# First mixture of experts: the last three tiles' rows reach the first expert by products with a table of slots instead of scatter and load

## The chip, the cores and the metric

One core of one Trainium2 chip runs the whole program in one launch. The metric is the device time of that launch in microseconds (us), the median of several runs. TensorE is called PE here, VectorE DVE, ScalarE ACT, GpSimd POOL, and SyncE (which only issues DMAs) SP.

## The reference, cut to what matters

The program computes attention over 2 batches of 8 heads (1152 keys, 576 pooled queries, head size 64), gives its output (N = 1152 tokens of 512 numbers) to a first mixture of 8 experts, and the result of that to a second one. The change lies in the first mixture. Each token goes to its best expert, if that expert still has one of its 288 slots free; the token's gate weight scales it:

```python
for i in range(N):
    e = expert_idx[i]
    if counts[e] < capacity:          # capacity = 288
        disp[e, counts[e]] = x[i]; pos[i] = counts[e]; counts[e] += 1; keep[i] = True
h = np.maximum(np.einsum('ecd,edf->ecf', disp, w1), 0.0)   # w1: 512 x 1024 for each expert
y = np.einsum('ecf,efd->ecd', h, w2)                       # w2: 1024 x 512
for i in range(N):
    if keep[i]: out[i] = gate_w[i] * y[expert_idx[i], pos[i]]
```

The second mixture sends all 1152 tokens through all 8 experts. It takes the longest part of the time (from about 512 us to the end) and isn't touched.

## The kernel before, in words

Each engine has its own list of instructions, written out by hand, and waits on semaphores. float32 operands of the large products are split into a high part (rounded, `hi`) and a rest (`lo`), so that three fast products (hi*hi, hi*lo, lo*hi) stand for one. ACT makes every high part and DVE (for activations) or POOL (for weights) every low part.

The tokens of attention lie in tile `x`: 10 row tiles, five for each batch (`QT` = 5; the fifth has 64 rows). Routing is done in three groups, `GROUPS`: tiles 0 to 4 (the first batch, done long before attention ends), tiles 5 and 6, and tiles 7 to 9, which come last. For each group DVE works out the expert, the slot and the gate weight of each row, ACT (for groups 1 and 2, `scale_rows`) multiplies the rows by the gate weight, and POOL scatters them by an indirect DMA, one for each tile (`scatter_rows`, L583), into `slots_in` in HBM, a zeroed list of 8 x 288 slots. When all ten scatters have landed, expert 0's 288 rows are loaded back in four column blocks (`drow[0]`, L431 on SP's queue and L869 on ACT's) and expert 1's in one piece (`drow[1]`, L808 on ACT's queue).

PE then runs `expert1(0)`: `turn_rows(0, c)` (L1554) transposes the column blocks c = 0 to 3 into four PSUM banks; ACT and DVE take each out as hi and lo (`dt_evac`; ACT at L691, DVE at L1178); `hidden` (L1565) multiplies with w1, first the blocks f = 0 to 3 of the hidden units, column block by column block, then f = 4 to 7; each f waits for the evacuation of f-4 (`h_evac`, ACT L817, DVE L1184). `project_t` (L1582) multiplies with w2; half way through its first column it transposes expert 1's second column block (`turn_rows(1, 1)`), which waits until ACT and DVE have evacuated that expert's first one.

Weights come in four DMAs of 1 MB for each expert, all on SP's queue: w1 in halves (L391), w2 in halves (L395). Each half of `raw` is loaded again when the low parts made from it are done (`lo_done`). ACT splits w1 and w2 in eight pieces each (`hi_w1`, `hi_w2`), POOL makes the rests (`lo_w1` L567, `lo_w2` L572). In `expert1(0)` ACT's list alternates: `h_evac` of expert 0's block f, then `hi_w1(1, f)`, for f = 0 to 7, and then `dt_evac(1, 0)`; `hi_w1(1, 0)` needs the first half of expert 1's w1. SP's list in this place is: second half of expert 0's w1, two blocks of `drow[0]`, second half of expert 0's w2 (it waits until a block of `drow[0]` has landed), and then the first half of expert 1's w1.

Of the kernel before, what the change touches and what calls it, by code (L numbers as in the profile page):

```python
# [13 lines left out]
def build_attention_moe_moe(nc, q, k, v, moe_w_gate, moe_w1, moe_w2, moe2_w_gate, moe2_w1, moe2_w2, out, CAP):  # L14
# [6 lines left out]
    G = B * NH  # L21
# [35 lines left out]
    with ctx:  # L57
# [3 lines left out]
        def sem(name):  # L61
            return ctx.enter_context(nc.semaphore(name))
# [33 lines left out]
        dts = [acts[:, HB + HD + i * DC * CAP:HB + HD + (i + 1) * DC * CAP].rearrange("p (c n) -> p c n", c=DC)  # L96
               for i in (0, 1)]
        GW = [2 * P, 2 * P + QL]
        PTB = 2 * KJ * sum(GW)
# [19 lines left out]
        lt = small[0:2 * LO, 0:N]  # L119
        assert N <= S  # L120

        HN, QN, UF = N // 2, N // 4, FF // 4
# [75 lines left out]
        BTURN2 = RING[2]  # L198
        GROUPS = [(0, QT), (QT, QT + 2), (QT + 2, RT)]

        consts = sem("consts")
# [78 lines left out]
        sk_step = sem("sk_step")  # L280
        acc_scaled = sem("acc_scaled")
        rw1_loaded = sem("rw1_loaded")
        rw2_loaded = sem("rw2_loaded")
# [79 lines left out]
        def _(sp):  # L363
# [64 lines left out]

            sp.wait_ge(scattered, 16 * RT)
            for c in (1, 3):  # L430
                sp.dma_start(drow[0][:, :, c * P:(c + 1) * P],  # L431
                             slots_in[0:CAP, c * P:(c + 1) * P].rearrange("(t p) d -> p t d", p=SR))\
                  .then_inc(d0_loaded[c], 16)
            sp.wait_ge(d0_loaded[3], 16)
            load_w2(0, 0, 1)

            def load_expert(moe, ex, n, parts=range(4)):
# [43 lines left out]
        def _(pool):  # L481
# [130 lines left out]
            values_hi(G - 1, 1)  # L612
            values_lo(G - 1, 1)
            scatter_rows(1, *GROUPS[1])
            scatter_rows(2, *GROUPS[2])
            for f in range(FC):
                lo_w1(0, f)
# [71 lines left out]
        def _(act):  # L689
# [60 lines left out]
            def scale_rows(group):  # L750
                act.wait_ge(gate_done, group + 1)
                act.wait_ge(x_done, G + group - 1)
                for n in range(*GROUPS[group]):
                    t = n - QT
                    part = x[0:qw(t), t, DM:2 * DM]
                    nc.scalar.activation(part, part, ACT.Copy, scale=gate[0:qw(t), n:n + 1]).then_inc(scaled_act, 1)

            def hi_w1(n, f):

# [32 lines left out]
            evac_ot(G - 1, 1)  # L792
            scale_rows(1)
            exp_gate(2)
            scale_rows(2)

# [4 lines left out]

            for f in range(FC):
                hi_w1(0, f)
# [62 lines left out]

            act.wait_ge(scattered, 16 * RT)
            for c in (0, 2):
                act.dma_start(drow[0][:, :, c * P:(c + 1) * P],  # L869
                              slots_in[0:CAP, c * P:(c + 1) * P].rearrange("(t p) d -> p t d", p=SR))\  # L870
                   .then_inc(d0_loaded[c], 16)
            load_rows(1)
            for c in range(DC):
# [90 lines left out]
        def _(dve):  # L964
# [147 lines left out]

            def expert_starts():
                dve.wait_ge(tot_ready, 1)
                rstep(nc.vector.tensor_scalar_min(held[:, :], psum[:, BTOT, 0:E], float(CAP)))
                rstep(nc.vector.tensor_tensor(tmp[:, 0:E, :], tri[:, :, :],
                                              held[:, :].unsqueeze(1).broadcast_to([P, E, E]), ALU.mult))
# [41 lines left out]
            for b, bank in ((1, BTURN), (2, BTURN2)):  # L1159
# [12 lines left out]
                scatter_index(b)  # L1172
            expert_starts()
            owner_index()

# [34 lines left out]
            for c in range(DC):  # L1210
                dt_evac(0, c)
            for e in range(E):
                expert1(e)
# [181 lines left out]
        def _(pe):  # L1395
# [148 lines left out]
            totals()  # L1544

            def turn_rows(e, c):
                if e == 0:
                    pe.wait_ge(d0_loaded[c], 16)
                else:
                    if c == 0:  # L1550
                        pe.wait_ge(d_loaded, 16 * e)
                    pe.wait_ge(dt_done, DC * e + c)
# [249 lines left out]
```

## Time and profile before

| what | value |
|---|---|
| median of 3 runs | 1286.75 us (1286.26 to 1286.86) |
| the profiled execution | 1286.11 us, its span 1284.3 us |
| mean granted TensorE clock | 0.991 of full speed |
| PE busy | 1249.0 us, 97% of the span |
| chain of work that ended last | 93% PE, 3% DVE, 2% ACT |
| attention ends, first mixture starts on PE | 281.9 us, 291.9 us |
| first mixture ends, second starts | about 512 us |

The span runs from the first to the last instruction; the 1.8 us between it and the run's time lie outside. An idle stretch is given with the engine and line that released it. "Landing" of a DMA is when its semaphore rises, counted from its issue. In the view of stretches, PEclk is the granted clock (1.00 is 2.4 GHz, 0.50 is 1.2 GHz).

### The profile page before, as it was taken

To read this page: it belongs to the slowest core of one execution; us is meant where nothing else is said; L and a number is where in the kernel's file an instruction comes from. 1 tells how busy PE (TensorE), PEld (TensorE's weight loads), DVE (VectorE), ACT (ScalarE), POOL (GpSimd) and SP (SyncE) were. 2 spreads that over 40 slices of the span, in tenths; PEclk is the share of its full clock that TensorE was granted. 3 is DMA by queue.
4 is the path that set the end of the run, shared out by engine and by line. 5 is a ranking of instruction groups with operands and counts; after the bars stand their busy time and mean duration, and the time that the engine had idled before them with its cause. 6 is when DMAs were issued, how large, how long until landed. Compare 5 with 4: busy or idle time off the path is not lost.

```text
span 1284.3 us, 23005 instructions
## 1 busy us (share of the span) xinstructions
PE 1249.0 (97%) x8056; PEld 1168.6 (91%) x8056; DVE 712.1 (55%) x1760; ACT 550.1 (43%) x1220; POOL 641.1 (50%) x529
## 2 busy tenths in 40 slices
PE   7999999968999999899999999999999999999998
PEld 6999999968999999889989989988988998998996
DVE  7999999972222221676655534534544543543552
ACT  6888777764665543323223223322412412422320
POOL 6655557429888764525335335344443442533512
PEclk9999999998999999999999999999999999999999
DMA  4364433228676542111111112011111010110001
GB/s 126 111 189 142 142 99 126 84 97 261 160 162 210 185 157 66 33 33 38 63 33 57 43 33 65 33 33 65 33 39 59 33 65 33 33 65 33 33 0 68
DMA packets 72452, 107.26 MB, mean 84 GB/s; under 512 B 7206, under 2 KB 38758, under 8 KB 72384
## 3 DMA queue, kind: packets, MB, share of 16 engines
q1 hardware_dynamic: 67792, 97.29, 23.4%
q10 hardware_dynamic: 2816, 4.72, 2.2%
q0 software_dynamic: 1776, 4.37, 0.9%
q8 instruction: 39, 0.64, 0.2%
q14 instruction: 29, 0.24, 0.1%
HBM read 94.92 MB, written 11.81 MB: 83 GB/s over the span
## 4 chain that ended last, share of the span: by engine, by line
PE 93%; DVE 3%; ACT 2%; issue 1%; DMA 1%; POOLq 0%; DVEq 0%; ACTq 0%
PE psum L1655 31%; PE psum L1699 26%; PE psum L1582 8%; PE psum L1565 7%; PE psum L1417 6%; PE psum L1427 6%; PE psum L1442 5%; PE psum L1644 2%; PE psum L1460 1%; ACT wsplit L691 1%; PE psum L1554 1%; DVE raw L976 1%; DVE acts L985 1%; ACT acts L691 0%; DVE x L1277 0%
## 5 line engine op out<-in xcount | busy, mean ns | idle before, releaser
L1655 PE MATMUL psum<-wsplit,acts 128*128 128x512 f32 x1728 | 396.8, 390 | 0.0
L1655 PEld LDWEIGHTS psum<-wsplit,acts 128*128 128x128 f32 x1728 | 322.9, 188 | 66.2
L1699 PE MATMUL psum<-acts,wsplit 128*128 128x288 f32 x1800 | 260.8, 295 | 0.0
L1699 PEld LDWEIGHTS psum<-acts,wsplit 128*128 128x128 f32 x1800 | 247.3, 188 | 1.2
L648 POOL TENSOR_TENSOR wsplit<-raw,wsplit 128x512 fp32r<-128x512 f32 x64 | 85.9, 1364 | 301.8 <-ACT wsplit L691 301.8
L1381 DVE SCALAR_TENSOR_TENSOR x<-psum,eqr,x 128x512 f32<-128x512 f32 x126 | 94.6, 751 | 234.1 <-PE psum L1655 234.1
L638 POOL TENSOR_TENSOR wsplit<-raw,wsplit 128x512 fp32r<-128x512 f32 x109 | 137.9, 1307 | 143.0 <-ACT wsplit L691 143.0
L930 ACT ACTIVATE acts<-psum 128x288 fp32r<-128x288 f32 x240 | 92.2, 410 | 193.4 <-DVE psum L1347 118.3
L691 ACT ACTIVATE acts<-psum 128x384 fp32r<-128x384 f32 (+2 forms) x304 | 120.2, 448 | 116.0 <-PE psum L1582 56.0
L691 ACT ACTIVATE wsplit<-raw 128x512 fp32r<-128x512 f32 x301 | 169.6, 622 | 0.1
L937 ACT ACTIVATE raw<-psum 128x288 f32<-128x288 f32 x60 | 24.4, 407 | 298.4 <-PE psum L1699 298.4
L985 DVE TENSOR_TENSOR acts<-psum,acts 128x384 fp32r<-128x384 f32 (+1 forms) x240 | 122.5, 512 | 8.2 <-ACT acts L691 6.1
L1331 DVE SCALAR_TENSOR_TENSOR acts<-psum,acts 128x288 fp32r<-128x288 f32 x240 | 103.7, 453 | 35.9 <-ACT acts L930 28.6
L1699 PE MATMUL psum<-wsplit 128*128 128x288 f32 x720 | 115.0, 295 | 0.0
L1417 PE MATMUL psum<-wsplit,acts 128*128 128x384 f32 x480 | 105.3, 355 | 7.2 <-DVE acts L1139 7.2
L1582 PE MATMUL psum<-acts,wsplit 128*128 128x288 f32 x768 | 109.2, 298 | 0.0
L1565 PE MATMUL psum<-acts,wsplit 128*128 128x288 f32 x768 | 107.0, 300 | 0.8 <-DVE acts L1178 0.6
L1565 PEld LDWEIGHTS psum<-acts,wsplit 128*128 128x128 f32 x768 | 105.3, 192 | 1.3 <-POOL wsplit L567 0.9
L1582 PEld LDWEIGHTS psum<-acts,wsplit 128*128 128x128 f32 x768 | 103.2, 188 | 0.0
L1699 PEld LDWEIGHTS psum<-wsplit 128*128 128x128 f32 x720 | 102.2, 188 | 0.0
L572 POOL TENSOR_TENSOR wsplit<-raw,wsplit 128x512 fp32r<-128x512 f32 x64 | 80.5, 1297 | 34.7 <-ACT wsplit L691 34.7
L1442 PE MATMUL psum<-acts,wsplit 128*128 128x256 f32 (+1 forms) x576 | 90.7, 297 | 0.8 <-DVE acts L985 0.8
(168 smaller groups left out, 1476.4 us busy)
## 6 DMA issues: line engine op xcount, KB each, us to landing
raw<-in_moe_w_dram SPq DMA_DIRECT2D x32, 1024.0 KB, 5.5
raw<-in_moe_w_dram SPq DMA_DIRECT2D x64, 512.0 KB, 4.3
raw<-in_k_dram SPq DMA_DIRECT2D x15, 576.0 KB, 3.7
raw<-in_q_dram SPq DMA_DIRECT2D x15, 576.0 KB
raw<-in_v_dram SPq DMA_DIRECT2D x16, 288.0 KB
slots_in<-zero SPq DMA_DIRECT2D x3, 1536.0 KB, 8.7
x<-slots_in ACTq DMA_DIRECT2D x7, 576.0 KB, 6.7
out_dram<-zero SPq DMA_DIRECT2D x3, 768.0 KB, 6.6
```

The source lines that it names most:

```text
L638: pool.tensor_tensor(w1f[1][:, x, :, :], src, w1f[0][:, x, :, :].bitcast(F32), ALU.subtract).then_inc(w1_lo, 1)
L691: nc.scalar.activation(out, in_, ACT.Copy).then_inc(s, 1)
L930: nc.scalar.activation(to, psum[:, bank, 0:QN], ACT.Relu).then_inc(h2_hi, 1)
L985: nc.vector.tensor_tensor(pts[r][1][:, js, col:col + qw(t)], psum[:, BPT + m % TBANKS, 0:CH].rearrange("p (j n) -> p j n", j=JC)[:, :, 0:q ...
L1331: nc.vector.scalar_tensor_tensor(hs[1][:, l, cols], psum[:, bank, 0:QN], 0.0, hs[0][:, l, cols].bitcast(F32), ALU.max, ALU.subtract).then_ ...
L1381: nc.vector.scalar_tensor_tensor(acc[:, n, :], psum[:, PB[i], :], pr[:, n, bass.ds(e, 1)], acc[:, n, :], ALU.mult, ALU.add).then_inc(y2_do ...
L1417: last = mm(psum[:, s_bank(t, c), 0:CH], qs[u][i][:, t * P:(t + 1) * P], ksp[u][:, c * CH:(c + 1) * CH], start=(i == 0), stop=(i == 1))
L1442: last = mm(psum[:, BPV, 0:GW[r]], vsp[v % 2][:, j, :], pts[r][i][:, j, :], start=(n == 0), stop=(n == VSTEPS - 1))
L1565: last = mm(psum[:, f % HBANKS, 0:w], w1s[a][:, c, f * P:(f + 1) * P], src[z][:, c, cols], start=(c == 0 and (a, z) == (0, 0)), stop=(c == ...
L1582: last = mm(psum[:, BY + (DC * e + c) % 3, 0:CAP], w2s[a][:, f, c * P:(c + 1) * P], hd[z][:, f, :], start=(i == 0), stop=(i == 3 * FC - 1))
L1655: last = mm(psum[:, bank, :], hs[a][:, l, tile * P:(tile + 1) * P], w2f[z][:, l, :], start=(l == 0 and (a, z) == (0, 0)), stop=(l == LF - ...
L1699: last = mm(psum[:, bank, 0:QN], w1f[a][:, x, cc, i * P:(i + 1) * P], src(z, cc), start=(not adds and cc == 0 and (a, z) == (0, 0)), stop= ...
```

## The change

The rows of tiles 7 to 9 (group 2) no longer have to go through HBM to reach expert 0. POOL writes the numbers 0 to 287 to a tile (`slotid`); DVE compares them with each row's slot, which gives for each of the three tiles a table `hot` (rows x 288) with a one where a row has that slot of expert 0 (`late_hot`). ACT scales the rows and makes their high parts (`scale_late_rows`), DVE the low parts (`late_rows_lo`). PE multiplies both parts with the table (`place_late`), 24 products of 128x288 in all, into the four banks in which expert 0's columns are gathered; the eight of the last tile stand in pairs ahead of each column block's turn. `turn_rows(0, c)` is now an ordinary product with the identity that is added to the bank. `drow[0]` therefore waits for the scatters of groups 0 and 1 alone, and its four blocks all go on SP's queue. The scatters of group 2 are still done, for the other experts, but POOL waits for all of `drow[0]` first and has four `lo_w1` ahead of them. `drow[1]` is now loaded by SP, after all the scatters, and stands ahead of expert 1's first weights. Three of expert 0's w1 splits move ahead on ACT, and DVE's `expert_starts` and `owner_index` move behind the first expert's column evacuations.

```diff
@@ sync
-            sp.wait_ge(scattered, 16 * RT)
-            for c in (1, 3):
+            sp.wait_ge(scattered, 16 * GROUPS[1][1])
+            for c in range(DC):
                 sp.dma_start(drow[0][:, :, c * P:(c + 1) * P],
                              slots_in[0:CAP, c * P:(c + 1) * P].rearrange("(t p) d -> p t d", p=SR))\
                   .then_inc(d0_loaded[c], 16)
             sp.wait_ge(d0_loaded[3], 16)
+            sp.wait_ge(gate_done, 3)
             load_w2(0, 0, 1)
+            sp.wait_ge(scattered, 16 * RT)
+            sp.wait_ge(late_lo, LT)
+            sp.dma_start(drow[1], slots_in[CAP:2 * CAP, :].rearrange("(t p) d -> p t d", p=SR)).then_inc(d_loaded, 16)
@@ gpsimd
+            pool.wait_ge(pt_ready, SCH * G)
+            pool.iota(slotid, pattern=[[1, CAP]], base=0, channel_multiplier=0,
+                      allow_small_or_imprecise_dtypes=True).then_inc(slotid_done, 1)
             scatter_rows(1, *GROUPS[1])
+            for f in range(HBANKS):
+                lo_w1(0, f)
+            for c in range(DC):
+                pool.wait_ge(d0_loaded[c], 16)
             scatter_rows(2, *GROUPS[2])
-            for f in range(FC):
+            for f in range(HBANKS, FC):
                 lo_w1(0, f)
@@ scalar
+            def scale_late_rows():
+                act.wait_ge(gate_done, 3)
+                act.wait_ge(x_done, G + 1)
+                for i, n in enumerate(range(*GROUPS[2])):
+                    t = n - QT
+                    part = x[0:qw(t), t, DM:2 * DM]
+                    nc.scalar.activation(part, part, ACT.Copy, scale=gate[0:qw(t), n:n + 1]).then_inc(scaled_act, 1)
+                    act.wait_ge(scaled_act, t + 1)
+                    split_hi(xg[0][0:qw(t), i, :], part, late_hi)
...
             scale_rows(1)
+            for f in range(LT):
+                hi_w1(0, f)
             exp_gate(2)
-            scale_rows(2)
+            scale_late_rows()
...
-            for f in range(FC):
+            for f in range(LT, FC):
                 hi_w1(0, f)
...
-            act.wait_ge(scattered, 16 * RT)
-            for c in (0, 2):
-                act.dma_start(drow[0][:, :, c * P:(c + 1) * P],
-                              slots_in[0:CAP, c * P:(c + 1) * P].rearrange("(t p) d -> p t d", p=SR))\
-                   .then_inc(d0_loaded[c], 16)
-            load_rows(1)
@@ vector
+            def late_hot():
+                ts = tiles(2)
+                rstep(nc.vector.scalar_tensor_tensor(base[:, ts], drop[:, ts], float(E * CAP), pos[:, ts],
+                                                     ALU.mult, ALU.add))
+                dve.wait_ge(slotid_done, 1)
+                for i, n in enumerate(range(*GROUPS[2])):
+                    w = qw(n - QT)
+                    nc.vector.tensor_scalar(hot[0:w, i, :], slotid[0:w, :], base[0:w, n:n + 1], None,
+                                            ALU.is_equal).then_inc(hot_done, 1)
+
+            def late_rows_lo():
+                for i, n in enumerate(range(*GROUPS[2])):
+                    w, t = qw(n - QT), n - QT
+                    dve.wait_ge(late_hi, i + 1)
+                    nc.vector.tensor_tensor(xg[1][0:w, i, :], x[0:w, t, DM:2 * DM], xg[0][0:w, i, :].bitcast(F32),
+                                            ALU.subtract).then_inc(late_lo, 1)
...
-            expert_starts()
-            owner_index()
+            late_hot()
+            experts_held()
+            late_rows_lo()
...
             for c in range(DC):
                 dt_evac(0, c)
+            expert_starts()
+            owner_index()
@@ tensor
+            def place_late(i, c):
+                n = GROUPS[2][0] + i
+                w = qw(n - QT)
+                pe.wait_ge(hot_done, i + 1)
+                pe.wait_ge(late_lo, i + 1)
+                for a in (0, 1):
+                    mm(psum[:, dt_bank(0, c), 0:CAP], xg[a][0:w, i, c * P:(c + 1) * P], hot[0:w, i, :],
+                       start=(i == 0 and a == 0), stop=False)
+
+            pe.wait_ge(pos_read, 3)
+            for i in range(LT - 1):
+                for c in range(DC):
+                    place_late(i, c)
+
             def turn_rows(e, c):
                 if e == 0:
+                    place_late(LT - 1, c)
                     pe.wait_ge(d0_loaded[c], 16)
+                    for t in range(ST):
+                        last = mm(psum[:, dt_bank(0, c), t * SR:(t + 1) * SR], drow[0][:, t, c * P:(c + 1) * P],
+                                  ident[0:SR, 0:SR], start=False, stop=(t == ST - 1))
+                    last.then_inc(dt_ready, 1)
+                    return
```

On SP the place is the one behind attention's loads. Before (`x<-slots_in` is `drow[0]`; L391 is w1, L395 w2; the last row is expert 1's w1):

```order
L391 DMA raw<-in_moe_w_dram 128x4x512 [waits pt_ready]
L391 DMA raw<-in_moe_w_dram 128x4x512 [waits misc_ready,vs_done]
L431 DMA x<-slots_in 96x3x128 [waits scattered]
L431 DMA x<-slots_in 96x3x128
L395 DMA raw<-in_moe_w_dram 128x4x512 [waits d0_loaded3]
L391 DMA raw<-in_moe_w_dram 128x4x512 [waits lo_done] x2
```

In the change (L401 is w1, L405 w2, and 96x3x512 is `drow[1]`):

```order
L401 DMA raw<-in_moe_w_dram 128x4x512 [waits pt_ready]
L401 DMA raw<-in_moe_w_dram 128x4x512 [waits misc_ready,vs_done]
L441 DMA x<-slots_in 96x3x128 [waits scattered]
L441 DMA x<-slots_in 96x3x128 x3
L405 DMA raw<-in_moe_w_dram 128x4x512 [waits gate_done,d0_loaded3]
L449 DMA x<-slots_in 96x3x512 [waits late_lo,scattered]
L401 DMA raw<-in_moe_w_dram 128x4x512 [waits lo_done] x2
```

All four blocks of `drow[0]` stand here now, and `drow[1]`, which waits for the last scatter, stands ahead of expert 1's w1.

On POOL the place is the one behind attention. Before (the scatters of groups 1 and 2, then the low parts of expert 0's w1 and w2):

```order
L583 DMA slots_in<-x,sidx 2304x512 [waits scaled_act,idx_done]
L583 DMA slots_in<-x,sidx 2304x512 [waits scaled_act]
L583 DMA slots_in<-x,sidx 2304x512 [waits scaled_act,idx_done]
L583 DMA slots_in<-x,sidx 2304x512 [waits scaled_act] x2
L567 TENSOR_TENSOR wsplit<-raw,wsplit 128x4x128 [waits hi_done] x8
```

In the change:

```order
L629 IOTA small 128x288 [waits pt_ready]
L597 DMA slots_in<-x,sidx 2304x512 [waits scaled_act,idx_done]
L597 DMA slots_in<-x,sidx 2304x512 [waits scaled_act]
L581 TENSOR_TENSOR wsplit<-raw,wsplit 128x4x128 [waits hi_done] x4
L597 DMA slots_in<-x,sidx 2304x512 [waits d0_loaded3,idx_done,d0_loaded2,scaled_act,d0_loaded1,d0_loaded0]
L597 DMA slots_in<-x,sidx 2304x512 [waits scaled_act] x2
L581 TENSOR_TENSOR wsplit<-raw,wsplit 128x4x128 [waits hi_done] x4
```

Four low parts of w1 and the wait for all of `drow[0]` now stand ahead of the last three scatters.

## Rows read from the trace of the kernel before

**Rows 1.** The page: the chain that ended last, by engine.
```profile
PE 93%; DVE 3%; ACT 2%; issue 1%; DMA 1%; POOLq 0%; DVEq 0%; ACTq 0%
```

**Rows 2.** Timeline of PE, 281 to 345: start, length, work, idle before and releaser.
```profile
291.93 1.22 PE L1554 MATMUL psum<-ident,x 96*128 96x96 f32 x6 [10.00 <-DMA x<-slots_in]
293.75 3.22 PE L1565 MATMUL psum<-acts,wsplit 128*128 128x288 f32 x12 [0.60 <-DVE acts L1178]
...
303.75 6.66 PE L1565 MATMUL psum<-acts,wsplit 128*128 128x288 f32 x48 [0.17 <-DVE acts L1184]
```

**Rows 3.** Stretches of all engines: PE, PEld, DVE, ACT, POOL busy, PEclk, DMA share, GB/s.
```profile
282.50:283.00 0.50, 0.00 (x0) 0.00 (x0) 0.43 (x4) 0.50 (x2) 0.00 (x0) 0.60 0.98 369
...
299.60:299.80 0.20, 0.20 (x3) 0.20 (x2) 0.00 (x0) 0.00 (x0) 0.20 (x2) 0.82 1.15 430
```

**Rows 4.** The chain that ended last, 266 to 345: start, length, what.
```profile
300.82 2.08 ACT wsplit L691 x4
...
312.60 0.44 PE psum L1554 x3
```

**Rows 5.** Timeline of ACT, 268 to 345.
```profile
281.26 0.22 ACT L748 ACTIVATE ex<-tmp 128x24 f32<-128x24 f32 x1 [1.79 <-DVE tmp L1104]
282.23 1.94 ACT L756 ACTIVATE x<-x,st 128x512 f32<-128x512 f32 x3 [0.74 <-DVE st L1111]
284.08 4.77 ACT L691 ACTIVATE wsplit<-raw 128x512 fp32r<-128x512 f32 x9
...
303.09 0.62 ACT L691 ACTIVATE wsplit<-raw 128x512 fp32r<-128x512 f32 x1
...
311.40 0.46 ACT L691 ACTIVATE acts<-psum 128x288 fp32r<-128x288 f32 x1
```

**Rows 6.** The page: the group of DVE subtractions of 128x384 and 128x192.
```profile
L985 DVE TENSOR_TENSOR acts<-psum,acts 128x384 fp32r<-128x384 f32 (+1 forms) x240 | 122.5, 512 | 8.2 <-ACT acts L691 6.1
```

**Rows 7.** Groups of PE instructions, forms apart: the float32 product of 72 columns.
```profile
L1460 PE MATMUL psum<-raw 128*128 128x72 f32 x160 | 20.1, 271 | 0.5 <-ACT raw L720 0.5
```

**Rows 8.** Timeline of DVE, 268 to 345: last of routing, last of the owner index.
```profile
282.92 0.17 DVE L1099 SCALAR_TENSOR_TENSOR sidx<-st 128x3 uint32<-128x3 f32 x1
...
284.73 0.17 DVE L1127 SCALAR_TENSOR_TENSOR cidx<-st 128x10 uint32<-128x10 f32 x1
```

**Rows 9.** Timeline of POOL, 268 to 345.
```profile
281.02 0.97 POOL L583 DMA_INDIRECT slots_in<-x,sidx  x1 [0.30 <-issue]
283.85 0.97 POOL L583 DMA_INDIRECT slots_in<-x,sidx  x1 [1.86 <-ACT x L756]
...
286.40 0.91 POOL L583 DMA_INDIRECT slots_in<-x,sidx  x1 [0.30 <-issue]
287.33 9.85 POOL L567 TENSOR_TENSOR wsplit<-raw,wsplit 128x512 fp32r<-128x512 f32 x8
```

**Rows 10.** Timeline of SP, 230 to 330: DMA issues.
```profile
288.72 0.85 SPq L431 DMA_DIRECT2D x<-slots_in  x2
...
293.16 4.42 SPq L391 DMA_DIRECT2D raw<-in_moe_w_dram  x2
```

**Rows 11.** DMA queues, 281 to 284: packets, MB, share; q1 SP's, q0 POOL's.
```profile
q1 hardware_dynamic: 459, 0.94, 98.2%
q0 software_dynamic: 1, 0.00, 0.3%
```

**Rows 12.** DMA queues, 284 to 286.
```profile
q0 software_dynamic: 206, 0.71, 88.0%
q1 hardware_dynamic: 53, 0.08, 10.5%
```

**Rows 13.** DMA issues, 289 to 291: KB, median us to landing.
```profile
x<-slots_in SPq DMA_DIRECT2D x2, 144.0 KB, 3.2
```

**Rows 14.** DMA issues, 312 to 313: half of w1 with no other load in flight.
```profile
raw<-in_moe_w_dram SPq DMA_DIRECT2D x1, 1024.0 KB, 5.1
```

**Rows 15.** DMA issues, 293.16 to 293.5: expert 1's first half of w1.
```profile
raw<-in_moe_w_dram SPq DMA_DIRECT2D x1, 1024.0 KB, 9.7
```

More of the change, by code:

```diff
@@ L97, in build_attention_moe_moe @@
                for i in (0, 1)]
+        LT = 3
+        xg = [acts[:, HB + i * LT * DM:HB + (i + 1) * LT * DM].rearrange("p (t d) -> p t d", t=LT) for i in (0, 1)]
+        hot = acts[:, HB + 2 * LT * DM:HB + 2 * LT * DM + LT * CAP].rearrange("p (t n) -> p t n", t=LT)
+        assert 2 * LT * DM + LT * CAP <= HD
         GW = [2 * P, 2 * P + QL]
@@ L120, in build_attention_moe_moe @@
         assert N <= S
+        slotid = small[:, 0:CAP]
         HN, QN, UF = N // 2, N // 4, FF // 4
@@ L199, in build_attention_moe_moe @@
         GROUPS = [(0, QT), (QT, QT + 2), (QT + 2, RT)]
+        assert GROUPS[2][1] - GROUPS[2][0] == LT
         consts = sem("consts")
@@ L281, in build_attention_moe_moe @@
         acc_scaled = sem("acc_scaled")
+        slotid_done = sem("slotid_done")
+        hot_done = sem("hot_done")
+        late_hi = sem("late_hi")
+        late_lo = sem("late_lo")
         rw1_loaded = sem("rw1_loaded")
@@ L1111, in gate_weight, with experts_held, expert_starts @@
                 nc.vector.reciprocal(gate[:, ts], sume[:, ts]).then_inc(gate_done, 1)
-            def expert_starts():
+            def late_hot():
[13 more added lines that the diff above has]
+                                            ALU.subtract).then_inc(late_lo, 1)
+            def experts_held():
                 dve.wait_ge(tot_ready, 1)
                 rstep(nc.vector.tensor_scalar_min(held[:, :], psum[:, BTOT, 0:E], float(CAP)))
+            def expert_starts():
                 rstep(nc.vector.tensor_tensor(tmp[:, 0:E, :], tri[:, :, :],
```

## The prediction, made before the changed kernel ran

> **What bounds the kernel now.** I read the page's chain first: 93% of it is PE [rows 1], so in most of the program only PE's own work counts, and a change pays where PE waits. PE's timeline shows one such place at the head of the first mixture: it ran dry at 281.9 and waited 10.00 us for the first block of `drow[0]` [rows 2]. The stretches show what this wait also costs: the granted clock fell from 1.00 to 0.50 shortly after 282.5 and rose again just after 299.6 [rows 3]. At 0.50 twelve products took 3.22 us, later 48 took 6.66, 1.6 for twelve [rows 2]. The first 48 products (from 293.75 to 303.75) so took 10 us instead of about 6.4, and the transposes twice their time.
>
> The part that decides is the next one. From 300.4 on the chain leaves PE: it goes through ACT's four splits of w2 (300.82) and all that stands behind them in ACT's list, and comes back to PE only at 312.60, with `turn_rows(1, 1)` [rows 4]. ACT's row at 303.09 is `hi_w1(1, 0)`, the one at 311.40 `dt_evac(1, 0)` [rows 5]: 8.31 us without a pause for 8 splits, 7 evacuations and 2 clears. From 311.40 to PE's restart at 312.60 are 1.2 us more. I call 312.60 the gate. Behind it PE is bound by itself, so what the change is worth is how far the gate moves, whatever PE wins ahead of it.
>
> `hi_w1(1, 0)` needs expert 1's first half of w1. It was issued at 293.16 [rows 10] and landed 9.7 us later [rows 15], at 302.86, a quarter of a us before ACT used it. So before, PE, ACT and this load arrived at the same moment. The question is which is late after the change.
>
> **PE's part.** What goes: the wait for the scatters of group 2. What comes: 24 products of 128x288 and 12 ordinary float32 products in place of 12 transposes. ACT's path decides their start. Three `hi_w1` (0.53 each, nine took 4.77) fit in the 1.79 us that ACT idled before 281.26 [rows 5]. From 282.23 on ACT has for each of three tiles a scaling (0.65) and a split (0.62): 3.8 us, to 286.0 (before: 1.94). Then nine splits of weights at 0.53: 290.8. Only then may it evacuate the first block. DVE's tables: routing ends at 283.1 [rows 8]; one small step and three comparisons of 288 columns, each between 0.17 (its small steps) and 0.51 (a subtraction of 384 [rows 6]), taken at 0.35: 284.3, beside ACT. The subtractions of 512 (0.51 x 512/384 = 0.68) follow ACT's splits, the last to 286.7. PE starts at about 285.1, with the slow clock: sixteen products at 0.27 (3.22/12) to 289.4, two for the last tile 0.5, and the first block. A float32 product of 96 columns isn't in the trace; from below it costs a transpose (1.22/6 = 0.20 slow), from above, by columns from 72 (20.1/160 = 0.126 at full clock [rows 7]), 0.17 at full and 0.34 slow. I take the upper value, since the instruction is the same kind: 1.0 for three, 290.9; at most 0.07 x 12 = 0.8 us less in all. PE and ACT thus meet at 290.9, where the clock doesn't matter much. With evacuations of 0.41 and 0.47, `hidden` starts at about 292.2 (before 293.75). The clock rose 7.7 us after PE's restart at 291.93; the same from 285.1 is 292.8. So the next 24 products take 3.2, the two turns between them 0.8 each: the last block is ready at 297, ACT has its evacuation and four splits of w2 until 299.5 (its data: below), `h_evac` and DVE add 0.9, and PE comes to f = 4 at 300.3. Before it was 303.75: 3.4 us won. With the slow clock to the end of that stretch it would be 302.8, 1 us won. `expert_starts` and `owner_index` (283.1 to 284.9, 1.8 us [rows 8]) now lie on DVE between 297.9 and 299.7, about as `h_evac`'s high part ends: up to 0.2 us, off the gate. The numbers 0 to 287 on POOL are made while it idles.
>
> **The load's part.** Each step from rows:
> - Group 1's scatters were issued by 282.0 [rows 9], but between 281 and 284 the DMA engines moved one packet of POOL's queue q0 and 0.94 MB of SP's q1 [rows 11]; q0's data went from 284 on, 0.71 MB by 286 [rows 12]. Their 0.52 MB end at 285.5, landed at 285.7. That is not changed, and it is when SP may issue `drow[0]`.
> - Four issues on one queue at 0.43 apart (two took 0.85 [rows 10]): the last at 287.0, landed 3.2 later [rows 13], 290.2. PE doesn't need them sooner than that, except the first, which lands at 288.9.
> - SP then issues expert 0's second half of w2, at 290.2 (before 292.7); landed at 295.3 by 5.1 us [rows 14], ahead of ACT's need at 297.4.
> - POOL had waited for the same landing. Its scatters started 0.95 behind their release (283.85, against 282.9) and 1.28 apart [rows 9]: 291.1, 292.4, 293.7. After the last one (286.40 + 0.91) the landing took 1.41 until 288.72 [rows 9, 10]: so 296.0 at least. If q1's w2 holds them back as in rows 11, their 0.66 MB start at about 294.6 and, at 395 GB/s (0.79 MB in 2 us [rows 12]), take 1.7: landed 296.5. I take 296.4.
> - Only now `drow[1]` is issued, and 0.43 later expert 1's w1, at 296.8; before, it left at 293.16 [rows 10]. Alone it takes 5.1 [rows 14]: 301.9, the lower end. With `drow[1]`, 0.59 MB, ahead in the same queue: 1.5 more less the 0.43 of head start: 303.0. The upper end is 9.7, as before with 1 MB and more ahead: 306.5. I take 303.0, since only `drow[1]` is ahead.
>
> The rows show that q0 got nothing while q1 was full [rows 11]. The Trainium skill ("DMA: Bandwidth & Descriptors", section "Queues, rings and completion order") says that each DMA engine takes turns between its queues, a packet at a time. By that rule the scatters of group 2 would move beside w2 and land at 296.0, which makes the time 0.4 us less than mine; this trace doesn't agree with it.
>
> **The sum.** ACT comes to `hi_w1(1, 0)` at 299.5 + 0.3, waits until 303.0, and starts within 0.1 us of the 303.09 of before. Its list behind that is the same: 8.31 to `dt_evac(1, 0)`, 1.2 to the gate. `h_evac(7)` needs PE's f = 7: f = 5 waits for ACT's second evacuation, 303.0 + 0.5 + 0.9 = 304.4, then 3 x 1.6 = 309.2, needed at 310.6 (one evacuation and one split, 0.8, ahead of 311.40): covered. The gate lies at 312.55. PE's 3.4 us turn into a wait of 2.5 us in front of f = 5 and a longer one at the gate. Change: -0.05 us; bounds from the load -1.1 and +3.5. POOL's low parts: the scatters end at 294.6, twelve of 1.23 (9.85/8 [rows 9]) to 309.4, before 307.1; PE wants the last (`lo_w2(0, 7)`) behind the gate. Cover 3 us. `drow[1]` lands about 301, PE wants it at 309: covered, where before it was 13 us early. The profiled execution took 1286.11 (span 1284.3, 1.8 outside), 0.64 less than the median; with the sum 1286.05 for it and **1286.7** as a median.
>
> **Rivals.**
> 1. *The load comes early and PE's lead goes through.* For this `hi_w1(1, 0)` must find its data by 300.3 or so; then the gate moves by up to 3.4: 1283.3. For it: my steps of landings are medians of few, each could be 0.5 less. Against it: six steps in a row hang on each other, and the three scatters, 3.5 us of POOL, can't start before `drow[0]` has landed. It must save 2.7 us. I give 0.17.
> 2. *The clock falls in the new wait (slower).* PE idles from 301.9 to 304.4, in front of f = 5, and is then needed without pause. Before, it fell when PE had been idle from 281.9 to just after 282.5 and little busy ahead of that, and was back 7.7 us after the restart [rows 3]. If it falls at 304, f = 5 and 6 take 3.2 each to 310.8, f = 7 ends near 313.0 if the clock is back at 312; then 0.3 + 0.5 to `dt_evac(1, 0)` and 1.2: gate 315.0, 2.4 us late: 1289.2. With half of that stretch, 1 us late, 1287.8. It decides from a fall of more than about 3 us, since 1.3 us of cover lie at f = 7. The load late by 1 us, to 304, adds that 1 us: 1290.2. Chance 0.20 for a loss of 1 us or more, 0.10 for more than 2.6.
> 3. *`drow[1]` costs its successor nothing* (load at 301.9): 1285.7. Chance 0.15.
>
> The default of the clock is the slow one and activity releases it, says the Trainium skill ("TensorE: Matmul & The Clock Gate", section "What's actually happening"); rows 3 agree. By it an idle PE in front of f = 5 is exactly what speaks against this change, as in rival 2.
>
> **How the numbers follow.** The forecast (a change between -0.8 and +0.9) has 0.48, rival 3 0.15, rival 1 0.17, rival 2 0.20. Within 0.2% is 2.6 us, about what a measurement of this kernel can tell from no change: from 1284.2 to 1289.3. Faster has rival 1's 0.17; slower the 0.10 of rival 2; within it all the rest, 0.73. Of rival 1, which lies between 1283.2 and 1284.2, the range leaves out the lower part (0.07), of rival 2 the tail (0.10): 1283.6 to 1289.2.
>
> **What would show it.** Right: PE's first products at about 285, f = 4 near 300; ACT idle for some 3 us, released by a DMA, in front of `hi_w1(1, 0)` at about 303.0; PE idle in front of f = 5; the gate at 312.5; SP issuing `drow[1]` near 296.4. Step by step: last block of `drow[0]` landed near 290.2, POOL's late scatters from 291.1 on. Wrong: ACT's alternating stretch starting near 300 without a wait, or PE's clock at 0.50 again behind 303. From the gate to the end the time should be that of before within 0.3 us; if it is not, something that I took as covered isn't.

## The result, and the profile after

The changed kernel took 1298.74 us (median of 6 runs, 1296.11 to 1303.12) against 1286.61 for the kernel before on the same chip: a ratio of 1.0097, 95% interval 1.0084 to 1.0109. The forecast was 1286.7, with a chance of 0.10 for slower by over 0.2%. Its runs lie at two levels, three near 1296.2 and three between 1301.3 and 1303.1. The profiled one took 1296.2, span 1294.5, 10.2 more than the 1284.3 of before.

I went to the gate first, the restart of PE on `turn_rows(1, 1)`. It comes at 321.17, where before it was 312.60 [rows 4]: 8.6 of the 10.2 us are lost ahead of it. So the rows to read are those from 281 to 321. PE's timeline of the changed kernel (start, length, work, idle before and releaser):

```profile
288.48 4.96 PE L1601 MATMUL psum<-acts 128*128 128x288 f32 x18 [6.84 <-DVE acts L1154]
293.36 1.59 PE L1614 MATMUL psum<-ident,x 96*128 96x96 f32 x6
294.89 0.85 PE L1601 MATMUL psum<-acts 64*128 64x288 f32 x2
...
296.96 3.23 PE L1634 MATMUL psum<-acts,wsplit 128*128 128x288 f32 x12
...
303.71 0.91 PE L1614 MATMUL psum<-ident,x 96*128 96x96 f32 x6
304.40 3.43 PE L1634 MATMUL psum<-acts,wsplit 128*128 128x288 f32 x24
311.12 8.04 PE L1634 MATMUL psum<-acts,wsplit 128*128 128x288 f32 x48 [3.29 <-DVE acts L1231]
...
321.17 0.44 PE L1623 MATMUL psum<-ident,x 96*128 96x96 f32 x3
```

The late tiles' products start at 288.48 instead of 285.1, and f = 4 at 311.12, behind 3.29 us of idle time, instead of 300.3. DVE is named as the releaser both times. Its timeline at these two places:

```profile
281.19 0.18 DVE L1136 TENSOR_REDUCE st<-ex 128x3 f32<-128x24 f32 x1
281.40 4.01 DVE L1137 TENSOR_SCALAR st<-st 128x3 f32<-128x3 f32 x1
285.45 0.18 DVE L1138 RECIPROCAL st<-st 128x3 f32<-128x3 f32 x1
...
305.73 0.22 DVE L1164 TENSOR_REDUCE st<-tmp 128x8 f32<-128x64 f32 x1
305.98 1.01 DVE L1165 CAST starts<-st 128x8 uint32<-128x8 f32 x1
...
307.10 1.21 DVE L1169 TENSOR_TENSOR cnt<-oh,st 128x80 f32<-128x80 bf16 x1
...
308.62 0.85 DVE L1172 TENSOR_TENSOR st<-st 128x10 f32<-128x10 f32 x1
309.50 1.20 DVE L1173 SCALAR_TENSOR_TENSOR cidx<-st 128x10 uint32<-128x10 f32 x1
310.62 1.54 DVE L1231 SCALAR_TENSOR_TENSOR acts<-psum,acts 128x288 fp32r<-128x288 f32 x4
```

An addition to three numbers a partition takes 4.01 us. Nothing is waited for: the time is in the instruction's own length, so no list of waits shows it as one. POOL's timeline says what ran beside it:

```profile
281.68 3.70 POOL L581 TENSOR_TENSOR wsplit<-raw,wsplit 128x512 fp32r<-128x512 f32 x3
...
291.62 0.99 POOL L597 DMA_INDIRECT slots_in<-x,sidx  x1 [0.16 <-issue]
...
305.67 5.00 POOL L586 TENSOR_TENSOR wsplit<-raw,wsplit 128x512 fp32r<-128x512 f32 x4 [0.65 <-ACT wsplit L712]
```

The three `lo_w1` that the change moved ahead end at 285.38 and the addition at 285.41. The moved `expert_starts` and `owner_index` lie beside POOL's `lo_w2`: from the cast at 305.98 to 310.70 their steps take 4.7 us, and the row of DVE that PE waits for (L1231) starts 3.2 us after its input from ACT was done (307.45). I call these the first and the second hold-up.

ACT and SP, the engines of the prediction's load chain, in the same profile:

```profile
285.66 0.72 ACT L785 ACTIVATE x<-x,st 128x512 f32<-128x512 f32 x1 [4.50 <-DVE st L1138]
...
304.66 0.41 ACT L712 ACTIVATE acts<-psum 128x288 fp32r<-128x288 f32 x1 [2.51 <-PE psum L1614]
...
307.34 0.63 ACT L712 ACTIVATE wsplit<-raw 128x512 fp32r<-128x512 f32 x1
```

```profile
285.94 1.86 SPq L441 DMA_DIRECT2D x<-slots_in  x4
290.04 0.39 SPq L405 DMA_DIRECT2D raw<-in_moe_w_dram  x1
296.80 0.30 SPq L449 DMA_DIRECT2D x<-slots_in  x1
297.15 3.35 SPq L401 DMA_DIRECT2D raw<-in_moe_w_dram  x2
```

ACT's scaling is released by the held addition 3.4 us late, and `hi_w1(1, 0)` (307.34) has no wait in front: its load, issued at 297.15 and landed 7.1 us later, had been there since 304.3. The clock is the third thing to read. The stretch from 296 to 300:

```profile
296.00:300.00 4.00, 4.00 (x18) 3.84 (x17) 0.46 (x1) 0.41 (x1) 4.00 (x4) 0.50 0.57 130
```

PE had been busy without a gap since 288.48 and was still granted 0.50 (1.2 GHz); in the next us, 300 to 301, the mean is 0.70. I had the rise 7.7 us after the start of PE's work. And the clock fell once more while PE waited in front of f = 4:

```profile
310.00:311.00 1.00, 0.00 (x0) 0.00 (x0) 1.00 (x3) 1.00 (x2) 1.00 (x2) 0.92 0.02 8
311.00:312.00 1.00, 0.88 (x3) 0.88 (x4) 1.00 (x4) 0.47 (x1) 1.00 (x2) 0.50 0.61 45
```

### The profile page after: what moved, and what is told of

It reads as the page before. It is cut to its first block, busy times and chain, and to the rows that moved or that the text cites. A ratio compares the mean times of both kernels' runs of the same rounds, so it can differ in the third digit from the quotient of the medians.

```text
span 1294.5 us, 23106 instructions
## 1 busy us (share of the span) xinstructions
PE 1259.6 (97%) x8092; PEld 1177.3 (91%) x8092; DVE 721.6 (56%) x1767; ACT 552.8 (43%) x1223; POOL 641.7 (50%) x530
## 4 chain that ended last, share of the span: by engine, by line
PE 94%; DVE 4%; ACT 1%; issue 1%; DMA 0%; POOLq 0%; DVEq 0%
PE psum L1724 30%; PE psum L1768 26%; PE psum L1634 8%; PE psum L1651 8%; PE psum L1466 6%; PE psum L1476 6%; PE psum L1491 5%; PE psum L1713 2%; PE psum L1509 1%; PE psum L1623 1%; DVE raw L1003 1%; PE psum L1601 1%; DVE acts L1012 1%; ACT acts L712 0%; DVE x L1326 0%
```

## The experiments

Theory A: POOL's run of SBUF subtractions holds up DVE's small SBUF instructions, and both hold-ups come from it. Theory B: PE's own added work and its clock cost the time. All ratios are to the kernel before on the same chip.

**1. One hold-up or both taken out.** `e1_pool_waits` adds a wait on POOL, `e2_starts_back` puts two calls of DVE back ahead of the evacuations, `e3_both` does both.

```
 e1, e3      scatter_rows(1, *GROUPS[1])
            +pool.wait_ge(late_lo, LT)
             for f in range(HBANKS):
                 lo_w1(0, f)
 e2, e3      late_rows_lo()
            +expert_starts()
            +owner_index()
             def dt_evac(e, c): ...
```

> The change with one wait more: POOL makes expert 0's four early low parts of w1 only when DVE has the late rows' low parts (late_lo 3). Theory A (POOL's work on SBUF holds up DVE's small instructions, here and at the expert starts, and what PE loses with the clock follows from that): the 4.01 us instruction of the gate weights takes 0.3 at most, ACT scales the late rows from about 282.0 instead of 285.7, PE's first late products start near 285, the gate (the second turn of expert 1's rows, 321.2 in the change, 312.6 before) lies at 317 to 318.5, since the second hold-up stays; median 1292 to 1294.5. Theory B (PE's added products keep the clock at 0.50 until 300 and this alone is the loss): the clock rises near 300 as in the change, median above 1295.

> The change with expert_starts and owner_index back where they stood, ahead of the first expert's column evacuations on DVE. Theory A: the eight small instructions now take up to 1.2 us each beside POOL's low parts, but lie in DVE's idle time before 295.4; DVE's first low part of h_evac starts 0.4 us behind ACT's high part, PE's 3.29 us in front of f = 4 and the clock's fall there go; gate at 316 to 317.5, median 1290.5 to 1293. Theory B: no change at f = 4 beyond 1 us, median above 1294.5.

> Both edits together. Theory A: both hold-ups go; what is left is what the prediction summed, ACT waits for expert 1's w1 until about 303, gate at 312 to 313.5, median 1286 to 1288. Theory B: above 1292.

Measured were: e1 1302.47 us (ratio 1.0119, interval 1.0102 to 1.0136); e2 1289.61 (1.0022, 1.0012 to 1.0031); e3 1288.88 (1.0017, 1.0008 to 1.0027). The first hold-up went in e1: PE's late products start at 284.81. The median went the other way, and e1's DVE timeline says why:

```profile
298.42 17.28 DVE L1163 TENSOR_TENSOR tmp<-tri,st 128x64 f32<-128x64 f32 x1
315.73 0.22 DVE L1165 TENSOR_REDUCE st<-tmp 128x8 f32<-128x64 f32 x1
```

A product of 64 numbers, 0.2 us elsewhere, stood 17.28 us. POOL, in the same profile, worked from 295.94 to 315.6 without a pause:

```profile
295.94 5.04 POOL L581 TENSOR_TENSOR wsplit<-raw,wsplit 128x512 fp32r<-128x512 f32 x4
300.93 9.80 POOL L586 TENSOR_TENSOR wsplit<-raw,wsplit 128x512 fp32r<-128x512 f32 x8
310.69 4.91 POOL L581 TENSOR_TENSOR wsplit<-raw,wsplit 128x512 fp32r<-128x512 f32 x4
```

So e1's expectation missed: freeing DVE early let it meet POOL at another moment, where the second hold-up was nearly four times as long. Its median lies above 1295, as Theory B had it, but B's sign is absent: the clock rose at 289 and not near 300, and it fell only while PE waited for DVE.

In e2 the first hold-up is whole (4.01 us), and one instruction of the moved chain takes 1.32, beside a single `lo_w1`. Its median is below the expected 1290.5 to 1293. The gate of its profile (318.65) is above the expected one, but that profile is of the slowest of its ten runs (1294.05), in which the clock rose only at 304.6.

e3 missed narrowly (gate 314.06, median 1288.88 for 1286 to 1288). Its moved chain isn't free of POOL either: four steps are still held, among them

```profile
287.21 0.97 DVE L1166 CAST starts<-st 128x8 uint32<-128x8 f32 x1
...
290.70 1.20 DVE L1174 SCALAR_TENSOR_TENSOR cidx<-st 128x10 uint32<-128x10 f32 x1
```

but they lie where PE waits 0.54 us for DVE and no more. Together the two edits take back 9.9 of the 12.1 us of the change's median. e2's edit alone takes back 9.1; the 0.7 us between e2 and e3 isn't clear of noise, and e1's edit alone gave nothing back. So Theory A is shown for most of the loss, and it is the second hold-up that decides the median. Theory B is left with at most the rest.

**2. The hold-up put into the kernel before.** `e4_before_early_lo` is the kernel before, with three `lo_w1` between POOL's two groups of scatters and three `hi_w1` ahead on ACT, as in the change, and nothing else of it.

```
 scatter_rows(1, *GROUPS[1])
+for f in range(3):
+    lo_w1(0, f)
 scatter_rows(2, *GROUPS[2])
-for f in range(FC):
+for f in range(3, FC):
```

> The kernel before, with nothing of the new path, but three low parts of w1 on POOL ahead of group 2's scatters and three high parts ahead of the gate weights on ACT. Theory A: the same instruction of the gate weights takes about 4 us here too, ACT's scaling and the scatters come some 3 us later, PE restarts near 295 instead of 291.9; median 1288.5 to 1290.5. Theory B (nothing on POOL reaches DVE): the instruction takes 0.25, the scatters are late only by POOL's own order, 1.5 us at most; median within 1286.3 to 1288.

1290.75 us, ratio 1.0032 (1.0021 to 1.0044). DVE's gate addition, in this kernel L1114:

```profile
281.42 4.01 DVE L1114 TENSOR_SCALAR st<-st 128x3 f32<-128x3 f32 x1
```

It is the same 4.01 us without one product, table or moved load of the change. PE restarts at 295.39, as expected; the median is a little above the expected 1290.5. The gate stands at 315.71, 3.1 late. The span is 4.6 us longer, so 1.5 more are lost behind the gate; the next section comes back to them.

**3. What is held, and for how long.** `e6_no_eps` takes the held addition away; `e9_one_ahead` leaves one `lo_w1` of three ahead; `e8_change_again` is the change unchanged.

```
 e6          (group 2)
            -rstep(nc.vector.tensor_scalar_add(sume[:, ts], sume[:, ts], EPS))
 e9         -for f in range(HBANKS):
            +lo_w1(0, 0)
            +pool.wait_ge(late_lo, LT)
            +for f in range(1, HBANKS):
                 lo_w1(0, f)
```

> The changed kernel without the 1e-9 that group 2 (tiles 7 to 9) adds to its sum of gate exponentials; all else as in the change. Theory A (POOL's run of three operations holds DVE's instructions that read one SBUF operand with a scalar, and not every DVE instruction): the reciprocal that is now first passes, ACT's scaling of tile 7 starts near 282 instead of 285.66, and the hold falls on the next tensor_scalar of the slot chain, until about 285.4, with PE's late products at 287 to 288.5. Theory A2 (any DVE instruction that touches SBUF is held): the reciprocal is held to 285.4 and ACT's scaling still starts at 285.5 to 285.8. In either, the second hold-up (from 305 on) stays, so the median is 1294 to 1303.

> The changed kernel with one lo_w1 ahead instead of three: POOL then waits for DVE's late_lo before its other three early lo_w1. Theory A (a DVE instruction of the kinds that are held stands as long as POOL works without a pause): L1138's tensor_scalar_add takes about 1.6 us instead of 4.01 (three operations from 281.7 to 285.4 made 4.01, one ends near 282.9), ACT's scaling starts near 283.2, PE's late products near 286.0. Theory B (the hold is a fixed price of about 4 us that one POOL operation is enough for): 4.01 us as before, ACT's scaling at 285.7. The second hold-up stays in either, and by the run with the wait (17.28 us) it can be longer than in the change: median 1294 to 1303 in both.

> The changed kernel once more, unchanged, to see whether its runs near 1296 and near 1302 differ by the second hold-up of DVE. Theory A: a run near 1302 has one of DVE's instructions L1162 to L1173 held over several POOL instructions at a stretch (7 to 10 us) where the run at 1296.2 had four of about 1.2 us, and PE's f=4 comes at 315 to 318 instead of 311.1. Rival: those rows are the same, and the difference lies in the granted clock alone. A profile near 1296 shows neither.

In e6 (1297.96 us, ratio 1.0094, 1.0079 to 1.0109) DVE's next two instructions behind the sum are:

```profile
281.44 0.17 DVE L1139 RECIPROCAL st<-st 128x3 f32<-128x3 f32 x1
281.54 3.93 DVE L1112 TENSOR_SCALAR st<-st 128x3 f32<-128x3 f32 x1
```

The reciprocal passed and the hold fell on the next `tensor_scalar`, of the slot chain. It started ahead of POOL's run, as the held addition did in the change (281.40 against 281.68), so that I can't say whether a reciprocal started inside the run would pass. ACT started early, but PE needs the slots too. They were held once more, beside the fourth `lo_w1`, which POOL now ran at 286.18:

```profile
286.21 1.26 DVE L1143 SCALAR_TENSOR_TENSOR st<-st 128x3 f32<-128x3 f32 x1
```

So PE began at 289.38, later than the expected 287 to 288.5: no gain.

e9 has a hold for one operation, in its DVE timeline:

```profile
281.43 1.58 DVE L1139 TENSOR_SCALAR st<-st 128x3 f32<-128x3 f32 x1
...
299.85 16.20 DVE L1164 TENSOR_TENSOR tmp<-tri,st 128x64 f32<-128x64 f32 x1
```

1.58 for one operation and 4.01 for three: the hold ends with POOL's run, it isn't a fixed price. PE's late products came at 286.08, as expected (286.0). The second hold-up was long again (16.20) and the median 1302.6 (1.0122, 1.0106 to 1.0137), as e1's.

e8 gave 1299.62 (two runs, 1296.84 and 1302.39), but its profile was of the lower level, with DVE's rows where they are in the change, to 0.1 us. e1 and e9, whose hold lasted 16 to 17 us, stand at 1302.5 and 1302.6, where the change's upper runs are. That these runs have the long hold is therefore likely and not shown.

**4. What bounds the stage once DVE is free.** e3 still is 2 us slower than before. Its profile has a span of 1287.5, 3.2 longer: 1.5 of it at the gate (314.06) and 1.7 behind it. For the part at the gate, ACT's timeline of e3 has what the prediction named:

```profile
304.55 0.63 ACT L713 ACTIVATE wsplit<-raw 128x512 fp32r<-128x512 f32 x1 [1.80 <-DMA raw<-in_moe_w_dram]
```

`e5_w1_first` is e3 with expert 1's first half of w1 issued ahead of `drow[1]`; `e7_after_owner` is e5 with POOL's early `lo_w1` waiting for `cidx_done`; `e10_no_products` is e3 without the late products; `e11_both_again` is e3 unchanged.

```
 e5, e7     +sp.wait_ge(lo_done, WCH // 4)
            +load_w1(0, 1, 0)
             sp.wait_ge(scattered, 16 * RT)
 e7         -pool.wait_ge(late_lo, LT)
            +pool.wait_ge(cidx_done, 1)
 e10        -for a in (0, 1):
            -    mm(psum[:, dt_bank(0, c), 0:CAP], xg[a][...], hot[0:w, i, :], ...)
```

> The kernel of e3_both (both of DVE's hold-ups taken out), and SP issues the first half of the second expert's w1 ahead of the second list's drow loads instead of behind them. In e3_both ACT waited 1.80 us for that w1, at 304.55, and the gate (PE's turn_rows(1,1)) stood at 314.06. Load theory: ACT no longer waits in front of hi_w1(1,0), the gate comes at 310.0 to 312.3, and the median falls to 1284.5 to 1287. Rival (PE's own products and their clock bound the stage, the load only fills time that ACT had to spare): the gate stays at 313.5 to 314.5 and the median at 1288 to 1290. Second rival: the 144 KB loads now share the queue with w1 and land later, so PE waits for drow(1) and the median is above 1290.

> The kernel of e5_w1_first, with POOL's four early lo_w1 waiting until DVE has finished the owner index instead of only until it has finished the late slots. Theory A: the owner chain on DVE, about 1.0, 1.2, 0.9 and 1.2 us for its held instructions in e3_both, takes 0.2 each and ends 3 us earlier, so dt_evac of PE's late products is not late; POOL's lo_w1 and with it the scatters come 1 to 2 us later. Median 0 to 1 us below e5_w1_first. Rival: POOL's later lo_w1 holds up PE's hidden pass or the scatters, and the median is 0.5 to 2 us above e5_w1_first.

> The kernel of e3_both without the 24 products of the late tiles with the slot table (the late tiles' rows are left out of the first expert's input); POOL, DVE, ACT, SP and every load are as in e3_both. It prices PE's own added work. If that work bounds the stage (4.9 us of products at the lower clock, then 0.78 us in front of each column chunk): PE's first hidden product comes at 291 to 291.5, waits for lo_w1 and the landed rows as in e3_both, and the gate comes 1 to 3 us before e3_both's 314.06, median 1285.5 to 1287.5. If the load of the second expert's w1 (landed 304.5) bounds it: gate at 313.7 to 314.5, ACT still waits 1 to 2 us in front of hi_w1(1,0), median 1288 to 1290. PE idle from 281 to 290 can also keep the lower clock longer, as in the kernel before (up at 299.6): then 0 to 2 us slower than e3_both.

> The kernel of e3_both once more, unchanged, for the clock. In e5_w1_first and e7_after_owner PE's rows are the same to 0.1 us up to 289.2, yet the clock rose near 289 in one and near 300 in the other. If the rise hangs on the program, this profile shows it at 289.6, 292.9 and 296.1 as e3_both's did. If it falls differently from run to run of one program, it stands elsewhere by over 1 us, and the span differs from 1287.5 by 1 to 3 us with it.

| kernel | median us | ratio (95%) | PE starts | `hi_w1(1, 0)` | gate |
|---|---|---|---|---|---|
| e3_both | 1288.88 | 1.0017 (1.0008 to 1.0027) | 284.96 | 304.55 | 314.06 |
| e11_both_again | 1289.36 | 1.0016 (1.0005 to 1.0026) | 284.69 | 304.71 | 314.23 |
| e5_w1_first | 1289.42 | 1.0018 (1.0008 to 1.0028) | 284.65 | 302.34 | 313.20 |
| e7_after_owner | 1290.62 | 1.0031 (1.0019 to 1.0043) | 284.65 | 305.32 | 314.84 |
| e10_no_products | 1291.98 | 1.0032 (1.0020 to 1.0045) | 288.48 | 305.94 | 316.92 |

In e10, without the 24 products, the kernel isn't faster. PE waits instead for `drow[0]`, and ACT waits 4.51 us for the load, which left later, behind a `drow[1]` issued at 298.61 instead of 297.30; why the scatters ahead of it landed later isn't known. ACT was ready at 301.43, so even with e3's load it would have waited 3.1 us: where the load bounds, the products lie in time that it leaves free. The median of 1291.98 is above all three expectations, and the clock has a part in it. PE ran dry in front of f = 5, and the clock was at 0.50 from 306 to 312.5:

```profile
307.41 7.49 PE L1632 MATMUL psum<-acts,wsplit 128*128 128x288 f32 x36 [3.58 <-DVE acts L1234]
```

In e3 the same 36 products took 5.06. That is the prediction's rival 2, at the place that it named.

In e5 the wait in front of `hi_w1(1, 0)` went:

```profile
302.34 0.63 ACT L716 ACTIVATE wsplit<-raw 128x512 fp32r<-128x512 f32 x1
```

Here PE's chain sets the time, and of its start 7 us ahead of the kernel before only 0.75 us are left (302.34 against 303.09). The wait came back one load further, and SP shows why:

```profile
291.56 0.39 SPq L401 DMA_DIRECT2D raw<-in_moe_w_dram  x1
300.50 0.33 SPq L451 DMA_DIRECT2D x<-slots_in  x1
300.87 0.47 SPq L401 DMA_DIRECT2D raw<-in_moe_w_dram  x1
```

w1 left 6 us earlier than in e3, the late scatters landed at 300.50 instead of 297.30, and with them `drow[1]` and w1's second half, for which ACT waits at 308.01. The gate gained 0.9 us and the median nothing: the load theory's gate (310.0 to 312.3) was missed, because the transfer ahead of the scatters delayed them. From 293 to 296 SP's queue moved 536 packets and POOL's none.

e7's owner chain was undisturbed, as expected (the cast takes 0.17, the product of 80 numbers 0.24), but it isn't faster than e5; that its median is 1.2 higher isn't clear of noise. In the profiles the clock makes the difference and not DVE: ACT waits for no load at 305.32, PE's chain is that late. Up to 289.2 PE's rows of e5 and e7 are the same to 0.1 us, and e11 is e3 once more. Granted clock (last but two of the row) from 289 to 291 in e3 and then in e11:

```profile
289.00:291.00 2.00, 2.00 (x12) 1.52 (x11) 1.90 (x4) 2.00 (x5) 2.00 (x3) 0.90 0.50 148
```

```profile
289.00:291.00 2.00, 2.00 (x8) 1.64 (x8) 1.90 (x4) 1.47 (x3) 2.00 (x3) 0.50 0.51 151
```

This is one program, with 12 products against 8 in the same 2 us. e11 stayed at 0.50 to about 297; e3 fell back to 0.50 from 292.9 to 296.1. e5 was at 1.00 in this stretch (and at 0.50 from 292.6 to 295.7), e7 at 0.50. The gates of e3 and e11 are 0.17 apart all the same, since ACT waits for w1 in both, and their spans are both 1287.5, where 1 to 3 us of difference were expected. So ahead of the gate the moment of the rise costs time only where the load doesn't bound, as in e7. Theory B keeps that much: PE's chain with its clock is a second bound, close behind the load.

## Why the prediction was wrong

**The step that failed** is that DVE's small steps were taken at their lengths of before, while POOL was given work beside them. It stands in two places. The one that costs most is "`expert_starts` and `owner_index` ... up to 0.2 us, off the gate". I took 1.8 us from [rows 8], where POOL ran no subtraction beside them; beside `lo_w2` they took 5.2 in the profile (305.48 to 310.70), and about 18 in e1 and e9. Taking that out is worth 9.1 us in the medians (1298.74 with it, 1289.61 without). The other is "Three `hi_w1` ... fit in the 1.79 us that ACT idled" together with "routing ends at 283.1": I costed ACT's part of the move and never what POOL's three `lo_w1` do to DVE. This first hold-up is 3.76 us more for one instruction (4.01 against 0.25), and ACT and PE start 3.4 us later than predicted. What it costs by itself is shown in e4 (3.9 us in the median); in the change, taking it out gained nothing alone (e1) and 0.7 us on top of the other (e3 against e2). None of the three rivals had this mechanism. The slower one had a fall of the clock as its cause; in the change the clock fell as a consequence of the hold-up.

**The gate.** "8.31 us ... and 1.2 more" was right wherever nothing stopped ACT and PE in between: from `hi_w1(1, 0)` to the gate are 9.51 us before, 9.51 in e2 and e3, and 9.52 in e4, e7 and e11. It was longer in e5 (10.86, the wait for the next load) and in e10 (10.98, the clock). In the change it is 13.8 (307.34 to 321.17): 3.2 more from the second hold-up and the rest from the clock, which fell while PE waited for it, so that 48 products took 8.04 instead of 6.66. The fall in a wait was rival 2, but in front of f = 4 and not 5, and in a wait for DVE.

**The load's part** held: scatters from 291.62 (predicted 291.1), second half of w2 issued at 290.04 (290.2), `drow[1]` at 296.80 (296.4), w1 at 297.15 (296.8). It landed at 304.3 instead of 303.0: it took 7.1 us and not 6.2, so that term was 0.9 short, and its issue was 0.35 late. It bound nothing in the change, because ACT came 3 us later still; in e3 and e11 it bounds the stage, as forecast. The forecast would have needed +1.5 us for them (gate 314.06 against 312.55).

**PE's clock** was a coin toss that I wrote as a number: "the same from 285.1 is 292.8". The rise came after 4 us of work in e5, 12 in e3's repetition, 12 in the change and 16 in e7. In the change ACT's evacuation of the last column chunk came at 304.66, where I had 297. Of these 7.7 us 3.4 are the first hold-up and some 1.7 the clock (24 products of `hidden` in 4.9 us instead of 3.2).

**PE's added work** is the rest, over 2 us: another term that was too small. The float32 product of 96 columns, at "0.17 at full and 0.34 slow" from above, is dearer than that upper value: from the start of three to the next work are 1.53 us at the slow clock (293.36 to 294.89) and 0.69 at the full one (303.71 to 304.40), against 1.0 and 0.5. The last tile's pair took 0.8 slow, against 0.5. With this, and with the clock back at 0.50 for some 3 us, ACT came to `hi_w1(1, 0)` at 302.75 in e3 and at 302.34 in e5, and not at 299.8, though DVE held up nothing by more than 1 us there. Rival 1 let a lead of 3.4 us through to the gate; in e5, with the load out of the way, it was 0.75.

**"From the gate to the end the time should be that of before within 0.3 us"** failed by 1.6. The span grew by 10.2, the gate by 8.57. It lies where PE was counted as bound by itself at full clock. The stretch from 550 to 554, of the change and then of before:

```profile
550.00:554.00 4.00, 4.00 (x17) 3.81 (x16) 0.83 (x2) 1.35 (x2) 0.00 (x0) 0.60 0.00 0
```

```profile
550.00:554.00 4.00, 4.00 (x19) 3.28 (x19) 1.93 (x6) 4.00 (x9) 2.88 (x3) 1.00 0.00 0
```

PE is busy throughout in both, on other products by then; only the changed kernel's clock falls. A first fall of some 3 us is in both (from 528 before, from 536 in the change); this second one, 13 to 14 us behind it, is in eleven of the twelve profiles other than that of before, and missing in e1's and in the one of before. By my estimate some 3.4 us at half the clock cost 1.7, about what is missing here and what e3 (1.7), e4 (1.5) and e5 (1.4) lose behind the gate. e1, without the second fall, loses nothing there: its gate (328.76) and its span (1300.5) are both 16.2 later. Nothing there was edited. What decides it stays open, and one profile of before can't show that this kernel never has it.

No version beat the kernel before. With both hold-ups out of the way, PE starts 7 us earlier than before, but w1 must be issued 4.5 us later (297.65 against 293.16), because the late scatters have to wait until `drow[0]` has been read. And of the 7 us less than 1 is left when PE's chain, with its added work, reaches ACT's list.

## What to carry to other kernels

Before moving tensor work onto an idle POOL, list what DVE does in the same stretch: small SBUF steps on a critical chain can be stretched to the length of POOL's run. When an instruction of a few elements takes microseconds, no wait will show it; compare its length with the same instruction elsewhere, and its end with the end of another engine's. And when a wait is taken away in front of one engine, follow the next resource back to its issue: here it was the load behind the scatters.

## What the runs showed of the hardware that was not expected

- Held beside POOL's subtractions of 128x512 (1.23 to 1.25 us each): DVE's `tensor_scalar` of 3 elements (4.01 for three, 1.58 for one), a product of 64 (1.32, 16.20, 17.28), one of 80 (1.21), a cast of 8 (1.01), a subtraction of 10 (0.85), a product and sum of 10 (1.20). Not held: sums (`tensor_reduce`, 0.24 at 308.35 between two held ones), instructions that read PSUM (0.46 at 298.04 in e1, amid POOL's run), and one subtraction of 8 that began at 306.91, as one of POOL's operations ended (0.15). POOL itself wasn't slowed: three of its operations took 3.70 while DVE stood, and eight 9.85 in the kernel before [rows 9].
- The Trainium skill ("SBUF — State Buffer", section "Who interferes with whom") has the rule that I should have weighed: a VectorE instruction with two SBUF inputs, or a `tensor_scalar` or cast in a two-port mode, contends with GpSimd for a shared port pair, the later one is blocked until the other's instruction is done, and `tensor_reduce` never contends. What was held and what wasn't agrees with it, as far as the rows go: none shows in which mode an instruction ran. That the block ends with the other's instruction doesn't agree: 4.01 us beside operations of 1.23, and 17.28. Nor does the order of starts in the rows: the held addition began at 281.40 and POOL's first operation at 281.68.
- Some held instructions went on at about the end of the POOL operation then running (0.85 to 1.22 us, amid a run of four), others only at the end of the whole run (17.28 us, over a dozen operations). What tells them apart isn't settled.
- SP's queue took the DMA engines from POOL's again, as in [rows 11]. In the change POOL's first late scatter was issued at 291.62, and its queue moved nothing up to 294, while SP's moved w2 (0.20 MB in each half us from 292.5 on). In e5, with w1 (1 MB) ahead as well, the scatters landed 3.2 us later than in e3 (300.50 against 297.30); in e10, without it, 1.3 later.
- The granted clock isn't a function of the program alone: e3 and its repetition differ by some 8 us in where it first rose (289.4 and 297.4).
